# Bit hashes of q and k: four 128-row products in one bank, or eight 64-row products in two banks

## The chip, the cores and the metric

The kernel runs on one core of one Trainium2 chip. Five engines share that core's on-chip memory (SBUF) and accumulator memory (PSUM, eight banks on 128 partitions): TensorE (PE in the profile, with its weight loads shown apart as PEld), VectorE (DVE), ScalarE (ACT), GpSimd (POOL) and SyncE (SP), which here only starts transfers. Each engine runs its own instructions in order, and engines wait for each other on semaphores. The metric is the device time of one execution, in microseconds (us); lower is better.

## What is computed

Three layers follow each other: attention with hashed buckets on 2 x 8 heads of 768 rows and 64 columns, a soft mixture of 8 experts, and a feed-forward layer of 512 x 2048 x 512. The change touches the attention:

```python
q_bits = (np.einsum('bhsd,dk->bhsk', q, proj) > 0).astype(np.int64)
k_bits = (np.einsum('bhsd,dk->bhsk', k, proj) > 0).astype(np.int64)
powers = 2 ** np.arange(n_bits)
mask = np.sum(q_bits * powers, axis=-1)[:, :, :, None] == np.sum(k_bits * powers, axis=-1)[:, :, None, :]
scores = scale * np.matmul(q, k.transpose(0, 1, 3, 2))
scores = np.where(mask, scores, -1000000000.0)
...
attn = np.exp(scores)
attn = attn / (np.sum(attn, axis=-1, keepdims=True) + 1e-09)
return np.matmul(attn, v)
```

`proj` is 64 x 6, so a hash is six signs of six products with a row of q or k. All arithmetic is in float32.

## The kernel before

**One head at a time, six tiles each.** The 16 heads are worked through in order (m = 0 to 15; head 0 and the last three are written out, the others are a loop of two heads per turn). A head has 768 query rows, in six tiles (p = 0 to 5) of 128. For each tile there are four steps: TensorE makes the scores (`scores`, line 559: four products, each of 384 columns, with q and k split in a rounded part and a rest, and with the bits of the hash as 32 further rows, which push unequal buckets far away); VectorE finds the extreme of each row (`mins`, L968, then two tiny steps, L970 and L973); ScalarE makes the exponentials (`exps`, L846, which ends with a read of the row sums); TensorE turns the 128 x 768 result over in six transposes (`transpose_probs`, L575, three to a bank), and ScalarE or VectorE copies each bank out (L840, L961).

**The order on TensorE** in the body of head m, for each p: wait for the exponentials of tile p; scores of the tile two further on (for p = 4 and 5 these are tiles 0 and 1 of head m + 1); transposes of tile p. Between them lie, at p = 0 and p = 2, the two halves of the product with v of the head before (`times_v`, L585), at p = 3 the turning back of its result (`transpose_o`, L594), and at p = 4 the hashes of head m + 2 (`hashes`, L555). After the turning back, VectorE scales the result into `x_sb` (`scale_o`, L993) and adds one to the semaphore `x_scaled`.

**The hashes.** The host lays q and k out twice: `both` holds, for w = 0 (q) and w = 1 (k), the 64 rows of the head on partitions 0 to 63 and the same 64 rows again on partitions 64 to 127. `proj_w` is 128 x 32 with proj in its upper 64 rows and zeros in the lower 64, so the second copy counts for nothing in the hash. Four products of 384 columns write the four quarters (32 partitions each) of one PSUM bank, bank 7. float32 products are issued as two passes each, so the trace shows eight. VectorE turns the bank into bits (`take_hashes`, L978, then `hash_taken`), GpSimd scales them (L508), and four small transfers place them for the scores of head m + 2.

**The banks.** Scores lie in banks 0 to 3, the transposes in 4 and 5, the product with v (`o_ps`) in bank 6, the hashes in bank 7.

**The opening.** Heads 0 and 1 are hashed before any scores; their bits are taken by VectorE, and those of head 0 are placed by ScalarE (L871, four steps) before the first scores. Some products of ones (`warm`, L550) fill TensorE's gaps.

Of the kernel before, what the change touches and what calls it, by code (L numbers as in the profile page):

```python
# [25 lines left out]
ALU = mybir.AluOpType  # L26
# [7 lines left out]
DMA = 16  # L34


def kernel_program(nc, qk, v, consts, phi, w1, w2, w_in, w_out, out):
    B, H, _, _, S = qk.shape
    D = v.shape[3] // (S // 128)
# [6 lines left out]
    TILES = S // P  # L46
# [19 lines left out]
    with ExitStack() as ctx:  # L66
# [118 lines left out]
        s_ps = [ps[:, 2 * w:2 * w + 2, 0:HC] for w in range(2)]  # L185
        ring = [ps[:, 4 + b, 0:HC] for b in range(2)]
        o_ps = ps[:, 6, 0:HC]
        hash_ps = ps[:, 7, 0:HC]


        ones_set = sem("ones_set")
# [354 lines left out]
        def _(pe):  # L546
# [5 lines left out]
            def hashes(src):  # L552

                for j in range(NQ):
                    last = nc.tensor.matmul(hash_ps[j * QUAD:(j + 1) * QUAD, :], proj_w,  # L555
                                            src[:, j % 2, (j // 2) * HC:(j // 2 + 1) * HC], start=True, stop=True)
                last.then_inc(hash_ready, 1)

            def scores(m, r, p):
# [6 lines left out]
                                                start=(a is stack_a1), stop=(a is stack_a2))  # L566
                last.then_inc(scores_ready, 1)

            def transpose_probs(m, p):
                for b in range(2):  # L570
                    if not isinstance(m, int) or m * TILES + p > 0:
                        pe.wait_ge(t_taken[b], m * TILES + p)
                    for j in range(HALF):
                        kt = b * HALF + j
                        last = nc.tensor.transpose(ring[b][:, j * P:(j + 1) * P], probs[:, p % 2, kt * P:(kt + 1) * P],  # L575
                                                   ident[:, :])
                    last.then_inc(t_ready[b], 1)

            def times_v(m, r, b):

                pe.wait_ge(t_taken[b], m * TILES + TILES)
                for kt in range(b * HALF, (b + 1) * HALF):
                    for x in range(2):
                        at = place(r, HALF * x)
                        last = nc.tensor.matmul(o_ps[x * D:(x + 1) * D, :], nat_v[:, r, kt, :],  # L585
                                                probs_t[:, at:at + HALF, kt, :],
                                                start=(kt == 0), stop=(kt == TILES - 1))
                if b == 1:
                    last.then_inc(o_ready, 1)
# [24 lines left out]
            def body(m, r, k):  # L614
                for p in range(TILES):
                    if p == TILES - 2 and within(m, 1):

                        pe.wait_ge(q_low, m + 2)
                        pe.wait_ge(k_low, m + 2)
                        pe.wait_ge(k_again, m + 2)  # L620
                        pe.wait_ge(bits_in[1 - r], (k + 1) * NQ * DMA)
                    pe.wait_ge(probs_ready, m * TILES + p + 1)
                    if p + 2 < TILES or within(m, 1):
                        scores(*target(m, r, k, p))
                    transpose_probs(m, p)
                    if p == 0 and within(m, -1):
                        pe.wait_ge(v_in[1 - r], (k + r) * DMA)
                        times_v(m - 1, 1 - r, 0)
                    if p == 2 and within(m, -1):
                        times_v(m - 1, 1 - r, 1)  # L630
                    if p == HALF and within(m, -1):
                        transpose_o(m - 1)
                    if p == TILES - 2 and within(m, 2):
                        pe.wait_ge(qk_in[r], (k + 2) * 2 * DMA)
                        pe.wait_ge(hash_taken, m + 2)
                        hashes(both)
                    if p == TILES - 1 and within(m, -1):
                        pe.wait_ge(x_scaled, m)

            heads(pe, body)  # L640
# [317 lines left out]
        def _(dve):  # L958
# [16 lines left out]

            def take_hashes():

                nc.vector.tensor_scalar(bits[:, :], hash_ps, 0.0, bit_less, ALU.is_gt, ALU.subtract)\  # L978
                    .then_inc(hash_taken, 1)

            def norm(m, r):
# [163 lines left out]
def laid_out(q, k, v, proj, slots):  # L1145

    b, h, s, d = q.shape
    tiles = s // P
    turned = lambda x: x.reshape(b, h, P, tiles, d).transpose(0, 1, 4, 3, 2).reshape(b, h, d, s)
    qk = np.stack([np.concatenate([turned(x)] * 2, axis=2) for x in (q, k)], axis=2)  # L1150
    bits = proj.shape[1]
    quad = P // 4
    consts = np.zeros((P, P + slots + quad + 4), np.float32)
    consts[:, 0:P] = np.eye(P)
    for j in range(P // slots):
        consts[j * slots:(j + 1) * slots, P:P + slots] = np.eye(slots)
    at = P + slots
    for c in (0, bits):
        consts[0:d, at + c:at + c + bits] = proj
    at += quad  # L1160
    scale = 1.0 / float(np.sqrt(d))
    consts[0:d, at], consts[d:, at] = 1.0, -scale
    consts[0:d, at + 1], consts[d:, at + 1] = -scale, 1.0
    for j in range(4):
        first = j * quad + (0 if j % 2 else bits)
        consts[first:first + bits, at + 2] = 1.0
        consts[j * quad:(j + 1) * quad, at + 3] = 1.0 if j % 2 else -BIG
    return {"qk": qk, "v": v.reshape(b, h, P, tiles * d), "consts": consts}
# [19 lines left out]
```

## Time and profile before

| what | us |
|---|---|
| median of 3 runs | 457.51 (456.2 to 457.57) |
| the profiled execution, its own time | 456.16 |
| its span, first to last instruction | 454.4 |
| TensorE busy | 439.9 (97%) |
| ScalarE busy | 241.7 (53%) |
| VectorE busy | 282.4 (62%) |
| GpSimd busy | 131.7 (29%) |

The attention fills the first 240 us or so of the span. "Idle" in a row is the time in which an engine did nothing ahead of that instruction, and the name behind the arrow is what released it. The ends of matmuls in the trace are modelled; their starts are observed. A group `x4` stands at the start of its first instruction. The view of the chain of waits goes back from the last instruction: at each step to what released it or to the instruction ahead of it on the same engine.

### The profile page before, as it was taken

The page shows a single profiled execution, that of the slowest core. Times are in us where ns is not written, and L with a number is a line of the kernel's source. Part 1 is how long each engine was busy: PE and PEld are TensorE (multiplying, and loading weights), DVE is VectorE, ACT ScalarE, POOL GpSimd, SP SyncE. Part 2 cuts the span into 40 slices and gives each one's busy share as a digit, 9 for nine tenths or more (in the row PEclk, how much of TensorE's full clock was granted, in tenths as well). Part 3 has the DMA queues.
Part 4 walks back from the last instruction along what each step waited for, and adds up shares of the span by engine and source line. Part 5 has one row for each costly group of instructions (what it writes and reads, how often), then busy time and mean ns, then how long its engine had stood idle before and what let it go on. Part 6 is the DMA issues. An engine that isn't in the chain of part 4 may idle for free.

```text
span 454.4 us, 7996 instructions
## 1 busy us (share of the span) xinstructions
PE 439.9 (97%) x2859; PEld 321.4 (71%) x2859; DVE 282.4 (62%) x595; ACT 241.7 (53%) x485; POOL 131.7 (29%) x101
## 2 busy tenths in 40 slices
PE   7799999999999999999989999898999999999997
PEld 5667777676776767677666654366888888888885
DVE  3876766777766777667652510129997576657661
ACT  6787877878778787777773311128332222222111
POOL 3567655676555775557000000000000000000000
PEclk9899999999999999999999999999999999999999
DMA  4553553445544455446628199990000200020002
GB/s 172 164 206 129 184 189 118 166 132 183 187 130 153 143 176 183 143 145 216 209 81 328 64 380 398 409 374 8 1 0 2 92 1 0 1 94 1 1 0 92
DMA packets 27496, 64.26 MB, mean 141 GB/s; under 512 B 2896, under 2 KB 6992, under 8 KB 26960
## 3 DMA queue, kind: packets, MB, share of 16 engines
q1 hardware_dynamic: 27184, 63.35, 39.8%
q10 hardware_dynamic: 288, 0.59, 0.4%
q8 instruction: 15, 0.25, 0.2%
q14 instruction: 9, 0.07, 0.0%
HBM read 57.84 MB, written 3.15 MB: 134 GB/s over the span
## 4 chain that ended last, share of the span: by engine, by line
PE 93%; ACT 3%; DVE 2%; DMA 1%; issue 1%; SPq 0%; ACTq 0%; DVEq 0%
PE ps L565 17%; PE ps L585 15%; PE ps L575 13%; PE ps L825 10%; PE ps L827 10%; PE ps L826 10%; PE ps L748 3%; PE ps L729 3%; PE ps L555 2%; PE ps L805 2%; PE ps L550 2%; PE ps L654 1%; ACT arena L846 1%; DMA arena<-in_qk 1%; PE ps L594 1%; DVE low_raw L968 1%
## 5 line engine op out<-in xcount | busy, mean ns | idle before, releaser
L968 DVE TENSOR_REDUCE low_raw<-ps 128x1 f32<-128x768 f32 x96 | 91.6, 954 | 56.6 <-PE ps L565 54.8
L846 ACT ACTIVATE arena<-ps,exp_bias,exp_scale 128x768 f32<-128x768 f32 x96 | 95.2, 991 | 17.6 <-DVE exp_bias L973 16.6
L565 PE MATMUL ps<-stack_b,stack_a 96*128 96x384 f32 (+1 forms) x384 | 92.7, 364 | 3.4 <-ACT arena L846 2.9
L840 ACT COPY arena<-ps 128x384 f32<-128x384 f32 x160 | 69.9, 478 | 32.3 <-PE ps L575 32.2
L565 PEld LDWEIGHTS ps<-stack_b,stack_a 96*128 96x128 f32 (+1 forms) x384 | 62.9, 190 | 31.8 <-ACT arena L846 17.9
L575 PE MATMUL ps<-const,arena 128*128 128x128 f32 x576 | 79.8, 275 | 1.3 <-ACT arena L840 1.3
L825 PE MATMUL ps<-w_high,g_high 128*128 128x512 f32 x192 | 74.9, 390 | 1.7 <-DVE g_low L1117 1.5
L826 PE MATMUL ps<-w_low,g_high 128*128 128x512 f32 x192 | 74.7, 389 | 0.0
L827 PE MATMUL ps<-w_high,g_low 128*128 128x512 f32 x192 | 74.7, 389 | 0.0
L575 PEld LDWEIGHTS ps<-const,arena 128*128 128x128 f32 x576 | 69.6, 141 | 5.2 <-ACT arena L846 1.5
L946 ACT ACTIVATE arena<-ps 128x512 f32<-128x512 f32 x48 | 28.3, 599 | 79.7 <-PE ps L805 79.7
L585 PE MATMUL ps<-arena 128*64 128x384 f32 x384 | 68.8, 494 | 0.0
L1127 DVE TENSOR_TENSOR arena<-ps,arena 128x512 f32<-128x512 f32 x48 | 33.0, 688 | 20.2 <-ACT arena L946 20.2
L585 PEld LDWEIGHTS ps<-arena 128*64 128x64 f32 x384 | 24.8, 136 | 28.5 <-issue 28.5
L825 PEld LDWEIGHTS ps<-w_high,g_high 128*128 128x128 f32 x192 | 36.0, 188 | 10.1 <-issue 2.7
L527 POOL TENSOR_TENSOR stack_a<-arena,const 128x768 fp32r<-128x768 f32 x14 | 20.5, 1467 | 72.9 <-PE ps L565 62.3
L827 PEld LDWEIGHTS ps<-w_high,g_low 128*128 128x128 f32 x192 | 36.0, 188 | 7.5
L826 PEld LDWEIGHTS ps<-w_low,g_high 128*128 128x128 f32 x192 | 36.0, 188 | 7.4
L1117 DVE TENSOR_TENSOR g_low<-arena,g_high 128x512 fp32r<-128x512 f32 x48 | 33.2, 693 | 1.7
L491 POOL TENSOR_TENSOR stack_a<-arena,stack_a 64x768 fp32r<-64x768 f32 x16 | 29.2, 1825 | 6.1 <-ACT stack_a L863 6.1
L502 POOL TENSOR_TENSOR stack_b<-arena,stack_b 64x768 fp32r<-64x768 f32 x15 | 27.2, 1815 | 1.2
L1115 DVE CAST g_high<-arena 128x512 fp32r<-128x512 f32 x48 | 20.5, 428 | 4.7
(110 smaller groups left out, 412.6 us busy)
## 6 DMA issues: line engine op xcount, KB each, us to landing
ring_lo<-in_moe_w SPq DMA_DIRECT2D x6, 2048.0 KB, 11.9
ring_lo<-in_moe_w SPq DMA_DIRECT2D x12, 1024.0 KB, 5.8
arena<-in_qk SPq DMA_DIRECT2D x31, 384.0 KB, 3.4
arena<-in_moe_w SPq DMA_DIRECT2D x3, 2048.0 KB, 8.2
out<-ring_lo SPq DMA_DIRECT2D x12, 256.0 KB, 2.1
arena<-in_v SPq DMA_DIRECT2D x15, 192.0 KB, 2.4
x_sb<-in_moe_w SPq DMA_DIRECT2D x1, 2048.0 KB, 8.9
ring_lo<-in_moe_w_in SPq DMA_DIRECT2D x1, 2048.0 KB, 22.1
```

The source lines that it names most:

```text
L491: nc.gpsimd.tensor_tensor(stack_a2[r][lower, :], src[lower, 0, :], stack_a1[r][lower, :], ALU.subtract)\
L565: last = nc.tensor.matmul(s_ps[p % 2][:, c, :], a[r][0:used, rows], b[r][0:used, cols], start=(a is stack_a1), stop=(a is stack_a2))
L575: last = nc.tensor.transpose(ring[b][:, j * P:(j + 1) * P], probs[:, p % 2, kt * P:(kt + 1) * P], ident[:, :])
L585: last = nc.tensor.matmul(o_ps[x * D:(x + 1) * D, :], nat_v[:, r, kt, :], probs_t[:, at:at + HALF, kt, :], start=(kt == 0), stop=(kt == TI ...
L825: nc.tensor.matmul(ps[:, 4 + tt, :], g_high[:, s % DEEP, rows], w_h, start=(fi == 0), stop=False)
L826: nc.tensor.matmul(ps[:, 4 + tt, :], g_high[:, s % DEEP, rows], w_l, start=False, stop=False)
L827: last = nc.tensor.matmul(ps[:, 4 + tt, :], g_low[:, s % DEEP, rows], w_h, start=False, stop=(fi == FC - 1))
L840: nc.scalar.copy(probs_t[:, place(r, p), b * HALF:(b + 1) * HALF, :], ring[b].rearrange("p (a s) -> p a s", a=HALF)).then_inc(t_taken[b], 1)
L846: nc.scalar.activation(probs[:, p % 2, :].rearrange("p (c s) -> p c s", c=2), s_ps[p % 2], ACT.Exp, bias=exp_bias[:, r, p:p + 1], scale=ex ...
L968: nc.vector.tensor_reduce(low, s_ps[p % 2], axis=AX.XY, op=ALU.min).then_inc(min_found, 1)
L1117: nc.vector.tensor_tensor(g_low[:, s % DEEP, :], gated[:, s % 2, :], g_high[:, s % DEEP, :], ALU.subtract)\
L1127: nc.vector.tensor_tensor(gated[:, s % 2, :], ps[:, fi % 4, :], sig[:, s % 4, :], ALU.mult)\
```

## The change

The second copy of q and k is put to use. `proj_w` now holds proj in its lower 64 rows too. Each of the four hash products is split in two: rows 0 to 63 (the first copy) take the first 192 of its 384 columns, rows 64 to 127 (the second copy) the last 192. The eight products lie in eight different 64 x 32 tiles of the array. The two of one quarter write the same 32 partitions and so go to two banks: the first to bank 6, the second to bank 7. Bank 6 is also `o_ps`, so two waits come with it: the hashes must wait until VectorE has scaled the result of head m - 1 out of bank 6 (`x_scaled`), and the product with v at p = 0 must wait until the hashes were taken (`hash_taken`). The waits ahead of the hashes are moved in front of the last of the six transposes of p = 4.

```diff
-        hash_ps = ps[:, 7, 0:HC]
+        hash_ps = ps[:, 6:8, 0:HC // 2]
...
                 for j in range(NQ):
-                    last = nc.tensor.matmul(hash_ps[j * QUAD:(j + 1) * QUAD, :], proj_w,
-                                            src[:, j % 2, (j // 2) * HC:(j // 2 + 1) * HC], start=True, stop=True)
+                    for y in range(2):
+                        rows = slice(y * D, (y + 1) * D)
+                        first = (j // 2) * HC + y * (HC // 2)
+                        last = nc.tensor.matmul(hash_ps[j * QUAD:(j + 1) * QUAD, y, :], proj_w[rows, :],
+                                                src[rows, j % 2, first:first + HC // 2], start=True, stop=True)
                 last.then_inc(hash_ready, 1)
...
-            def transpose_probs(m, p):
+            def transpose_probs(m, p, meanwhile=lambda: None):
...
                         kt = b * HALF + j
+                        if kt == TILES - 1:
+                            meanwhile()
...
-                    transpose_probs(m, p)
+                    hashing = p == TILES - 2 and within(m, 2)
+
+                    def hashes_can_run():
+                        if hashing:
+                            pe.wait_ge(qk_in[r], (k + 2) * 2 * DMA)
+                            pe.wait_ge(hash_taken, m + 2)
+                            if within(m, -1):
+                                pe.wait_ge(x_scaled, m)
+
+                    transpose_probs(m, p, hashes_can_run)
                     if p == 0 and within(m, -1):
                         pe.wait_ge(v_in[1 - r], (k + r) * DMA)
+                        pe.wait_ge(hash_taken, min(m + 2, HEADS) if isinstance(m, int) else m + 2)
                         times_v(m - 1, 1 - r, 0)
...
-                    if p == TILES - 2 and within(m, 2):
-                        pe.wait_ge(qk_in[r], (k + 2) * 2 * DMA)
-                        pe.wait_ge(hash_taken, m + 2)
+                    if hashing:
                         hashes(both)
-                    if p == TILES - 1 and within(m, -1):
+                    if p == TILES - 1 and within(m, -1) and not within(m, 2):
                         pe.wait_ge(x_scaled, m)
...
-                nc.vector.tensor_scalar(bits[:, :], hash_ps, 0.0, bit_less, ALU.is_gt, ALU.subtract)\
+                nc.vector.tensor_scalar(bits[:, :].rearrange("p (y n) -> p y n", y=2), hash_ps, 0.0, bit_less, ALU.is_gt, ALU.subtract)\
...
     for c in (0, bits):
         consts[0:d, at + c:at + c + bits] = proj
+        consts[d:2 * d, at + c:at + c + bits] = proj
```

Lines after the change stand three to thirteen further down (L555 becomes L558, L565 becomes L568, L575 becomes L580, L585 becomes L590). On TensorE, in the body of a head of the loop around p = 4, the kernel before has this order (`arena` is the copied exponentials or `both`, `const` holds proj and the identity):

```order
L575 MATMUL ps<-const,arena 128x128 [waits t_taken0]
L575 MATMUL ps<-const,arena 128x128 x2
L575 MATMUL ps<-const,arena 128x128 [waits t_taken1]
L575 MATMUL ps<-const,arena 128x128 x2
L634 ISA
L555 MATMUL ps<-arena,const 32x384 [waits hash_taken,qk_in1]
L555 MATMUL ps<-arena,const 32x384 x3
L622 REGISTER_ALU
L565 MATMUL ps<-stack_b_51,stack_a_49 128x384 [waits probs_ready]
```

and the changed kernel this one:

```order
L580 MATMUL ps<-const,arena 128x128 [waits t_taken0]
L580 MATMUL ps<-const,arena 128x128 x2
L580 MATMUL ps<-const,arena 128x128 [waits t_taken1]
L580 MATMUL ps<-const,arena 128x128
L634 ISA
L580 MATMUL ps<-const,arena 128x128 [waits x_scaled,hash_taken,qk_in1]
L558 MATMUL ps<-arena,const 32x192 x8
L627 REGISTER_ALU
L568 MATMUL ps<-stack_b_51,stack_a_49 128x384 [waits probs_ready]
```

The waits now stand on the sixth transpose, with one semaphore more, and eight products of half the width follow. On TensorE at p = 0 of the next body, between the transposes and the product with v, the kernel before has:

```order
L575 MATMUL ps<-const,arena 128x128 [waits t_taken1]
L575 MATMUL ps<-const,arena 128x128 x2
L627 ISA
L581 ISA [waits v_in0]
L585 MATMUL ps<-arena 64x384 [waits t_taken0]
L585 MATMUL ps<-arena 64x384 x5
```

and the changed kernel:

```order
L580 MATMUL ps<-const,arena 128x128 [waits t_taken1]
L580 MATMUL ps<-const,arena 128x128 x2
L641 ISA
L642 REGISTER_ALU [waits v_in0]
L586 ISA [waits hash_taken]
L590 MATMUL ps<-arena 64x384 [waits t_taken0]
L590 MATMUL ps<-arena 64x384 x5
```

One wait more stands ahead of the product with v. The instructions of the other engines keep their order.

## Rows read from the trace of the kernel before

**Rows 1.** The page: busy share of two engines, and the chain by engine

```profile
PE 439.9 (97%) x2859; PEld 321.4 (71%) x2859; DVE 282.4 (62%) x595; ACT 241.7 (53%) x485; POOL 131.7 (29%) x101
...
PE 93%; ACT 3%; DVE 2%; DMA 1%; issue 1%; SPq 0%; ACTq 0%; DVEq 0%
PE ps L565 17%; PE ps L585 15%; PE ps L575 13%; PE ps L825 10%; PE ps L827 10%; PE ps L826 10%; PE ps L748 3%; PE ps L729 3%; PE ps L555 2%; PE ps L805 2%; PE ps L550 2%; PE ps L654 1%; ACT arena L846 1%; DMA arena<-in_qk 1%; PE ps L594 1%; DVE low_raw L968 1%
```

**Rows 2.** Timeline of head 12, p = 3 to 5: start us, us, engine, line

```profile
189.16 0.96 PE L565 MATMUL ps<-stack_b,stack_a 128*128 128x384 f32 x4
...
190.16 0.96 DVE L968 TENSOR_REDUCE low_raw<-ps 128x1 f32<-128x768 f32 x1 [1.54 <-PE ps L565]
...
191.55 0.56 DVE L993 TENSOR_TENSOR x_sb<-ps,recip 128x384 f32 x1
191.59 0.99 ACT L846 ACTIVATE arena<-ps,exp_bias,exp_scale 128x768 f32<-128x768 f32 x1 [0.24 <-DVE exp_bias L973]
...
192.02 0.95 DVE L968 TENSOR_REDUCE low_raw<-ps 128x1 f32<-128x768 f32 x1
...
192.48 0.19 ACT L846 ACTIVATION_READ_ACCUMULATOR arena<-ps,exp_bias,exp_scale 128x1 f32 x1
192.58 0.85 ACT L840 COPY arena<-ps 128x384 f32<-128x384 f32 x2
...
193.19 0.21 DVE L973 TENSOR_SCALAR exp_bias<-low_raw,exp_scale 128x1 f32<-128x1 f32 x1
193.44 0.62 DVE L978 TENSOR_SCALAR bits<-ps,const 128x384 fp32r<-128x384 f32 x1
193.44 0.99 ACT L846 ACTIVATE arena<-ps,exp_bias,exp_scale 128x768 f32<-128x768 f32 x1
```

**Rows 3.** Timeline of TensorE around the hashes of the same head, narrow windows

```profile
192.20 0.27 PE L575 MATMUL ps<-const,arena 128*128 128x128 f32 x1
192.41 0.52 PE L555 MATMUL ps<-arena,const 128*32 128x384 f32 x3
...
192.75 0.51 PE L555 MATMUL ps<-arena,const 128*32 128x384 f32 x4
193.19 0.44 PE L565 MATMUL ps<-stack_b,stack_a 128*128 128x384 f32 x1
```

**Rows 4.** Timeline at p = 0 of heads 2 and 13

```profile
39.56 0.19 ACT L846 ACTIVATION_READ_ACCUMULATOR arena<-ps,exp_bias,exp_scale 128x1 f32 x1
...
39.80 0.19 PEld L565 LDWEIGHTS ps<-stack_b,stack_a 128*128 128x128 f32 x1
...
194.33 0.19 ACT L846 ACTIVATION_READ_ACCUMULATOR arena<-ps,exp_bias,exp_scale 128x1 f32 x1
...
194.57 0.19 PEld L565 LDWEIGHTS ps<-stack_b,stack_a 128*128 128x128 f32 x1
```

**Rows 5.** Timeline of head 14, whose body has no hashes, p = 3 to 0

```profile
217.30 0.97 PE L565 MATMUL ps<-stack_b,stack_a 128*128 128x384 f32 x4
...
220.94 0.97 PE L565 MATMUL ps<-stack_b,stack_a 128*128 128x384 f32 x4 [0.32 <-ACT arena L846]
...
222.79 0.41 PE L565 MATMUL ps<-stack_b,stack_a 128*128 128x384 f32 x1 [0.23 <-ACT arena L846]
```

**Rows 6.** Timeline at p = 0 of head 1

```profile
25.31 0.19 ACT L846 ACTIVATION_READ_ACCUMULATOR arena<-ps,exp_bias,exp_scale 128x1 f32 x1
...
25.62 0.19 PEld L565 LDWEIGHTS ps<-stack_b,stack_a 128*128 128x128 f32 x1
```

**Rows 7.** Timeline of the opening, first hashes to first scores

```profile
6.74 0.92 ACT L864 ACTIVATE stack_b<-arena,const 64x768 fp32r<-64x768 f32 x1
6.86 0.62 DVE L978 TENSOR_SCALAR bits<-ps,const 128x384 fp32r<-128x384 f32 x1 [0.32 <-PE ps L555]
...
10.31 0.41 PE L565 MATMUL ps<-stack_b,stack_a 128*128 128x384 f32 x1 [0.56 <-ACT stack_b L871]
```

**Rows 8.** Busy time by window: us, PE, PEld, DVE, ACT, POOL, granted clock, DMA

```profile
14.80:18.20 3.40, 3.40 (x17) 3.18 (x16) 2.62 (x5) 2.48 (x6) 1.00 (x2) 0.51 0.12 29
```

## The prediction

> **What bounds the kernel now.** I read the page first. TensorE is busy 97% of the span, and the chain of waits puts 93% of it on TensorE, 2% on the hashes of L555 [rows 1]. Taken alone this says that every microsecond saved in the hashes comes off the time. The page can't show one thing, though: whether another engine arrives at the same moment. For that I took the timeline of one head around its hashes and asked for each group of scores how long its trigger, the end of the read of the row sums on ScalarE, had been there before the weight load started.
>
> After the hashes the scores start at 193.19 [rows 3], while their exponentials were ready at 192.48 + 0.19 = 192.67 [rows 2]: 0.5 us of room. But at the next turn, p = 0 of head 13, the exponentials are ready at 194.33 + 0.19 = 194.52 and the weight load starts at 194.57, 0.05 later [rows 4]. The same 0.05 stands at head 2 (39.56 + 0.19 = 39.75 to 39.80), and at each of the twelve heads 2 to 13, of which these are the first and the last. A constant lag behind the same event is what a wait looks like. TensorE shows no idle time there because its last transpose before it started just 0.03 earlier, so the chain stays on TensorE. Two engines reach this point together.
>
> **Where ScalarE's side comes from.** From the scores at p = 3 (189.16) to those at p = 0 (194.58) it is 5.42 us. TensorE's side is scores, transposes, the turning back, scores, transposes, hashes, scores, transposes, back to back. The other side has no hash in it [rows 2]: the scores of 189.16 release VectorE at 190.16 (idle 1.54 before, so nothing older is carried along); its three steps end at 191.56; ScalarE's exponentials start at 191.59, the row sums begin at 192.48, the two copies run from 192.58 to 193.43, the next exponentials start at 193.44, and their row sums end at 194.52. VectorE gives a second limit of the same length: scale_o of L993 from 191.55, the extreme from 192.02, the last small step to 193.40, and 0.04 later these exponentials. So even shorter copies would not bring 194.52 forward. From p = 0 on to the next p = 3 TensorE is late by itself, and no hash lies there.
>
> **Part 1: the hash block gets shorter.** From the start of the last transpose (192.20) to the next scores (193.19) it takes 0.99 us: 0.21 to the first hash product, 0.34 from the first pass to the second, 0.44 from the second to the scores [rows 3]. The second figure is mostly columns, the third is a pass plus 0.10, and the first is 0.10 more than the step between transposes of 0.11. (The Trainium skill, TensorEngine Tiling (Array Packing), Key Properties, says that a change of the tiling mode drains the engine; without such a fixed part the halved columns would save 0.49 of the 0.99, with it less.) With half the columns side by side I get 0.21 + 0.17 + 0.17 + 0.10 = 0.65, and 0.03 for issuing eight products per pass where four start within 0.02. That is 0.68, or 0.31 saved. The other end of this cost is that nothing overlaps in the two halves of the rows: then both passes take their 0.34 again, plus the 0.03, and the block is 0.03 longer. No product in this trace shares its columns of the array with another by rows, so both ends stay open; I take 0.31, since the four products by columns do overlap here (three start in the one window at 192.41 and the next pass only at 192.75).
>
> **Part 2: the wait for x_scaled.** scale_o ends at 191.55 + 0.56 = 192.11 [rows 2]. The weights of the last transpose load about 0.11 before it starts, at 192.10. With the lag of 0.05 seen in [rows 4] the load can't start before 192.16, and the transpose and the hashes slip by 0.06. If the wait is an instruction of its own, by about as much again: 0.06 to 0.13, and I take 0.10. The second copy on ScalarE, which needs this last transpose, starts only in the second half of 192.58 to 193.43, some 0.7 after 192.20, so the slip is covered on that side; if that cover were gone, it would go straight into the path. Queued behind the waiting transpose are the hashes and the scores of p = 5, which have the room of 0.5 us named above.
>
> **Part 3: the other waits.** hash_taken at p = 0 is given by L978, at work from 193.44 to 194.06 [rows 2], and the product with v comes two steps after 194.58, so it costs nothing; one more wait instruction is worked off while the six transposes before it run. If this cover failed, it would be the lag of 0.05 in 13 heads, 0.7 us. The load of q and k and hash_taken ahead of the hashes are waited for one transpose earlier and were long there. VectorE reads two banks in one instruction of the same size: 0.62, and the extreme behind it, at the next scores, isn't late. GpSimd and SP keep their order; the bits of the hash can only come earlier, and are used a head later.
>
> **The sum in the loop.** TensorE reaches the scores of p = 5 0.31 - 0.10 = 0.21 us earlier, at 192.98, still behind its exponentials. Its last transpose before p = 0 then starts at 194.34 in place of 194.55. The exponentials are ready at 194.52 as before. So TensorE stands idle for 0.2 us, and the scores of p = 0 start at 194.57: gain 0.00 in each of the twelve heads. What is late next is ScalarE, with VectorE level. The trace holds a natural test. The body of head 14 has no hashes at all. There the step from p = 3 to p = 0 is 222.79 - 217.30 = 5.49, not shorter than the 5.42 with hashes, and TensorE idles 0.32 and 0.23 waiting for ScalarE [rows 5]. With the whole block gone nothing is gained; with a third of it gone nothing can be.
>
> **The rest.** In the body of head 0 TensorE is later than ScalarE at the next p = 0: ready at 25.50, load at 25.62 [rows 6], so 0.12 - 0.05 = 0.07 us can be gained, once. In the opening the first hashes release VectorE's L978 (idle 0.32 before it), which would end at about 7.2 in place of 7.48. But the bits go on through ScalarE, busy with L864 until 6.74 + 0.92 = 7.66, and the first scores wait for ScalarE [rows 7]. So nothing moves there. Sum: 456.16 - 0.07 = **456.1 us** against the profiled execution. This lies 1.35 below the median of the runs, which stand at two levels (456.2 and 457.5); added to the median, the forecast is **457.4 us**. Less than 0.3% (1.4 us) is about what a measurement of this kernel can't tell from no change.
>
> **Rivals.** *The gain arrives* (faster). For it speaks the chain of waits, which is all TensorE, and the 2% for L555. It needs the exponentials at 194.52 to come earlier too, by a link from the hashes to ScalarE or VectorE that I have not seen. Against it speak [rows 4, 5]. It would give 14 x 0.21 = 2.9 us, up to 14 x 0.31 = 4.3: 454.5 to 453.2, say 454.2 on the scale of the median. Chance 0.09.
>
> *The row halves don't overlap* (slower; the change doesn't do what it says). The two products of a quarter run one after the other, the block stays at 0.99 + 0.03, and the slip of 0.10 for x_scaled is paid without cover, as TensorE has no room at p = 0. Then p = 0 comes 0.13 later in thirteen heads, 1.7 us: 459.1 on the scale of the median, with 0.09 to 0.16 per head 458.6 to 459.5. It decides from where the block saves less than the slip. Against it speaks only that products by columns overlap here. (The Trainium skill, TensorE: Matmul & The Clock Gate, Part 3, says that row and column tiles compose and start a few nanoseconds apart; no row here shows it, and by that rule this rival falls away.) Chance 0.10.
>
> *The opening's clock*. TensorE's granted clock fell to 0.51 from 14.8 to 18.2 us [rows 8], after TensorE had stood idle much of the time before. Shorter hashes leave it idle longer before the first scores than the 0.56 of [rows 7]. One more such stretch would cost up to half of 3.4 us, one fewer would give as much: 455.7 or 459.1. The heads' idle 0.2 us at a time is shorter than the idle 0.32 and 0.23 of head 14. Chance 0.07, split evenly.
>
> **How the numbers follow.** The forecast, no change, has 0.74. Its own time is 456.1 to 457.9, by the two levels of the runs. The range of 8 in 10 takes in that, a slip of the parts by some tenths, and the near ends of the clock rival: 455.5 to 458.6. Faster by over 0.3%: 0.09, half of the clock, and 0.03 for the levels of the runs, together 0.15. Slower: 0.10, and little of the clock and the levels, 0.14. Same: 0.71.
>
> **What the changed profile would show.** Part 1: from the last transpose to the scores about 0.78 with the slip, the second pass 0.17 to 0.20 after the first. Part 2: the last transpose before the hashes 0.06 to 0.13 late. The sum: at p = 0 of heads 2 to 13 the weight load still 0.05 behind the row sums, and now TensorE idle about 0.2 before it, released by ScalarE's L846; the step p = 3 to p = 0 still 5.42; TensorE's busy time less by some 3 us while the span stays. I am wrong if that step falls below 5.4, or if the second pass starts 0.34 after the first and the step grows.

## The result, and the profile after

| | before | after |
|---|---|---|
| median of 22 runs each, side by side | 456.67 us (456.07 to 457.65) | 456.03 us (455.37 to 457.71) |
| profiled execution | 456.16 us, span 454.4 | 456.08 us, span 454.3 |

The ratio is 0.9982, with a 95% interval of 0.9974 to 0.9989. The gain of 0.64 us lies well inside the 0.3% that the prediction calls no change, but the interval leaves 1 out: it is a small gain and not none (0.64 us by the medians, 0.8 by the ratio). The two profiled executions show only 0.08 of it. The sections below answer two questions: why the loop, which holds most of the hash blocks, gives nothing, and where the 0.6 us come from.

The profile after first. The page, busy share by engine and the chain by engine, beside [rows 1]:

```profile
PE 439.3 (97%) x2987; PEld 322.4 (71%) x2987; DVE 281.8 (62%) x595; ACT 240.7 (53%) x485; POOL 131.6 (29%) x101
...
PE 92%; ACT 3%; DVE 2%; DMA 1%; issue 1%; SPq 0%; DVEq 0%; ACTq 0%
```

There are 128 more matmuls and weight loads, since each of 16 blocks has eight products for four and two passes for each, and nothing else can be read off. TensorE's share is as before, and the chain still gives it nearly everything. A reader of the page alone would not see that TensorE now waits in every head.

Head 12 shows that. This is the timeline of the changed kernel in narrow windows (start us, us, engine, line, operation), beside [rows 2], [rows 3] and the head 13 part of [rows 4]:

```profile
189.04 0.44 PE L568 MATMUL ps<-stack_b,stack_a 128*128 128x384 f32 x1
...
192.14 0.30 PE L580 MATMUL ps<-const,arena 128*128 128x128 f32 x1
192.37 0.56 PE L558 MATMUL ps<-arena,const 64*32 64x192 f32 x16
192.56 0.37 PE L558 MATMUL ps<-arena,const 64*32 64x192 f32 x8
192.86 0.44 PE L568 MATMUL ps<-stack_b,stack_a 128*128 128x384 f32 x1
...
194.22 0.27 PE L580 MATMUL ps<-const,arena 128*128 128x128 f32 x1
194.22 0.19 ACT L859 ACTIVATION_READ_ACCUMULATOR arena<-ps,exp_bias,exp_scale 128x1 f32 x1
...
194.47 0.30 PEld L568 LDWEIGHTS ps<-stack_b,stack_a 128*128 128x128 f32 x2 [0.21 <-ACT arena L859]
194.47 0.44 PE L568 MATMUL ps<-stack_b,stack_a 128*128 128x384 f32 x1
```

The row of eight at 192.56 is the second half of the sixteen above it. From the last transpose (192.14) to the next scores (192.86) the block takes 0.72 us where it took 0.99: 0.23, then 0.19 from the first pass to the second, then 0.30. The scores of p = 5 come 3.82 after those of p = 3, and came 4.03 after them: 0.21 earlier. The last transpose before p = 0 starts at 194.22, 5.18 after p = 3. Then TensorE waits: the row sums end at 194.22 + 0.19 = 194.41, and the scores start at 194.47, 5.43 after p = 3 where it was 5.42. Between that last transpose and the scores there were 0.03 us before, and there are 0.25 now. Over the twelve heads 2 to 13 the mean step from p = 3 to p = 0 is 5.43 in both kernels. All of the 0.21 has turned into waiting for ScalarE.

Where to see this on a whole profile is the view of the waits (engine, line, what it waited for: us in total, times, longest), over the loop, 26 to 208 us. Before:

```profile
PEld ps L565 <- ACT arena L846: 12.9, 21, 0.6
```

and after:

```profile
PEld ps L568 <- ACT arena L859: 14.4, 38, 0.6
```

There are 17 more waits. Twelve are the new ones at p = 0, 2.6 us in all. The other five are old waits of 0.6 us each that the view before puts down to `issue` (18 times before, 13 after). The total grew by 1.5 us only, because it is the idle time of the weight load, and at the 13 scores behind the hashes that fell from 0.62 to 0.30 us each. So the number of waits tells more here than their time.

### The profile page after: what moved, and what is told of

It reads as the page before. It is cut to its first block, busy times and chain, and to the rows that moved or that the text cites. A ratio compares the mean times of both kernels' runs of the same rounds, so it can differ in the third digit from the quotient of the medians.

```text
span 454.3 us, 8251 instructions
## 1 busy us (share of the span) xinstructions
PE 439.3 (97%) x2987; PEld 322.4 (71%) x2987; DVE 281.8 (62%) x595; ACT 240.7 (53%) x485; POOL 131.6 (29%) x101
## 4 chain that ended last, share of the span: by engine, by line
PE 92%; ACT 3%; DVE 2%; DMA 1%; issue 1%; SPq 0%; DVEq 0%; ACTq 0%
PE ps L568 17%; PE ps L590 15%; PE ps L580 13%; PE ps L838 10%; PE ps L840 10%; PE ps L839 10%; PE ps L761 3%; PE ps L742 3%; PE ps L818 2%; PE ps L550 2%; ACT arena L859 1%; PE ps L558 1%; PE ps L667 1%; DVE low_raw L981 1%; DMA arena<-in_qk 1%; PE ps L599 1%
## 5 line engine op out<-in xcount | busy, mean ns | idle before, releaser
L859 ACT ACTIVATE arena<-ps,exp_bias,exp_scale 128x768 f32<-128x768 f32 x96 | 95.2, 991 | 17.5 <-DVE exp_bias L986 14.8
L568 PE MATMUL ps<-stack_b,stack_a 96*128 96x384 f32 (+1 forms) x384 | 93.0, 364 | 3.9 <-ACT arena L859 2.8
L568 PEld LDWEIGHTS ps<-stack_b,stack_a 96*128 96x128 f32 (+1 forms) x384 | 63.0, 190 | 30.5 <-ACT arena L859 19.7
L580 PE MATMUL ps<-const,arena 128*128 128x128 f32 x576 | 80.8, 275 | 1.3 <-ACT arena L853 1.3
L580 PEld LDWEIGHTS ps<-const,arena 128*128 128x128 f32 x576 | 70.0, 141 | 6.5 <-ACT arena L859 1.5
L590 PE MATMUL ps<-arena 128*64 128x384 f32 x384 | 68.8, 494 | 0.0
L590 PEld LDWEIGHTS ps<-arena 128*64 128x64 f32 x384 | 24.8, 136 | 28.5 <-issue 28.5
```

The costliest lines, as they stand in the source:

```text
L568: last = nc.tensor.matmul(s_ps[p % 2][:, c, :], a[r][0:used, rows], b[r][0:used, cols], start=(a is stack_a1), stop=(a is stack_a2))
L859: nc.scalar.activation(probs[:, p % 2, :].rearrange("p (c s) -> p c s", c=2), s_ps[p % 2], ACT.Exp, bias=exp_bias[:, r, p:p + 1], scale=ex ...
```

## Experiments

Eleven variants and the changed kernel once more ran, in four groups, each group on a chip of its own with its own runs of the kernel before beside it (medians 456.72, 456.76, 456.34 and 456.70 us). Line numbers in a fence are those of that kernel.

### Is the loop bound by ScalarE? The block taken away, and each half of it alone

**The hashes of the loop left out.** One product of 32 columns keeps the signal going.

```diff
+            def hashes_left_out(src):
+                nc.tensor.matmul(hash_ps[0:QUAD, 0:QUAD], proj_w, src[:, 0, 0:QUAD], start=True, stop=True)\
+                    .then_inc(hash_ready, 1)
...
                         pe.wait_ge(hash_taken, m + 2)
-                        hashes(both)
+                        hashes_left_out(both)
```

> The kernel before, with the hashes in the loop of heads left out: one product of 32 columns stands in their place, so the bits of head 1 serve all later heads. TensorE's block from the last transpose to the scores falls from 0.99 to about 0.3 us. My theory (ScalarE and VectorE set the scores of p = 0): the step from the scores of p = 3 to those of p = 0 stays at 5.42 us, TensorE idles some 0.7 us ahead of them, and the time moves by 0.0 to -0.2 us. Rival (TensorE alone bounds the attention, as the chain of waits says): 14 x 0.7 = 9.8 us less, about 447.

Measured: 457.2 us beside 456.72 of the kernel before; ratio 1.0004 (0.9993 to 1.0014). Head 12 of it, timeline, p = 3, the small product, p = 5 and p = 0:

```profile
190.45 0.44 PE L570 MATMUL ps<-stack_b,stack_a 128*128 128x384 f32 x1
...
193.69 0.25 PE L561 MATMUL ps<-arena,const 128*32 128x32 f32 x2
194.02 0.44 PE L570 MATMUL ps<-stack_b,stack_a 128*128 128x384 f32 x1
...
195.38 0.27 PE L580 MATMUL ps<-const,arena 128*128 128x128 f32 x1
195.63 0.19 ACT L851 ACTIVATION_READ_ACCUMULATOR arena<-ps,exp_bias,exp_scale 128x1 f32 x1
...
195.87 0.44 PE L570 MATMUL ps<-stack_b,stack_a 128*128 128x384 f32 x1 [0.22 <-ACT arena L851]
```

The scores of p = 5 now come 3.57 after p = 3, 0.46 earlier than before, and those of p = 0 come 5.42 after it, as before. Of the 0.49 from the last transpose to them nearly all is waiting for ScalarE. Nearly the whole block is gone, and nothing is gained; the natural test of [rows 5] said the same.

**The waits of the change alone**, with the four old products in one bank (the diff is against the changed kernel).

```diff
-        hash_ps = ps[:, 6:8, 0:HC // 2]
+        hash_ps = ps[:, 7, 0:HC]
...
-                    for y in range(2):
-                        rows = slice(y * D, (y + 1) * D)
...
+                    last = nc.tensor.matmul(hash_ps[j * QUAD:(j + 1) * QUAD, :], proj_w,
+                                            src[:, j % 2, (j // 2) * HC:(j // 2 + 1) * HC], start=True, stop=True)
```

> The changed kernel with its waits, but with the old hashes: four products of 128 rows and 384 columns in bank 7. The last transpose ahead of the hashes slips by 0.06 us as in the changed kernel, and the block stays 0.99. My theory: TensorE had 0.00 to 0.02 us of room at p = 0, so 0.04 to 0.06 us go into each of 13 heads: +0.5 to +0.8 us against the kernel before. Rival (the slip is covered like the gain): 0.

Measured: 457.53 us beside 456.72, ratio 1.0016 (1.0005 to 1.0027). The step from p = 3 to p = 0 grew from 5.432 to 5.498 on average, and its last transpose now starts 0.03 before the scores, so this kernel is bound by TensorE there. 0.066 in 13 heads is 0.86 us, and the medians differ by 0.81. (The other part of a head is about 0.01 shorter in this profile, so from head 1 to head 13 the scores at p = 0 lose 0.66: 168.93 before, 169.59 here.) This is the price of the wait for `x_scaled` when nothing covers it: real, and about two thirds of the 0.10 that the prediction took. In the changed kernel the shorter block covers it.

**Sixty-four rows, but one copy**: the waits of the change, four products on the first copy alone, each of 384 columns, in bank 7 (again against the changed kernel).

```diff
-        hash_ps = ps[:, 6:8, 0:HC // 2]
+        hash_ps = ps[:, 7, 0:HC]
...
-                        last = nc.tensor.matmul(hash_ps[j * QUAD:(j + 1) * QUAD, y, :], proj_w[rows, :],
-                                                src[rows, j % 2, first:first + HC // 2], start=True, stop=True)
+                    last = nc.tensor.matmul(hash_ps[j * QUAD:(j + 1) * QUAD, :], proj_w[0:D, :],
+                                            src[0:D, j % 2, (j // 2) * HC:(j // 2 + 1) * HC], start=True, stop=True)
```

> The changed kernel with four hash products of 64 rows and 384 columns in bank 7, that is, the rows' half alone and nothing beside it by rows. Theory: a product of 64 rows streams its columns as long as one of 128, so the passes stand 0.35 us apart, the block is 0.98, and the time is that of the run with the waits only, +0.5 to +0.8. Rival (64-row tiles are quicker by themselves): passes 0.19 apart and the time of the changed kernel.

Measured: 458.09 us beside 456.72, ratio 1.0035 (1.0018 to 1.0051). Its head 12, timeline, hashes and the scores of p = 5:

```profile
193.10 0.85 PE L555 MATMUL ps<-arena,const 64*32 64x384 f32 x8
...
193.88 0.44 PE L565 MATMUL ps<-stack_b,stack_a 128*128 128x384 f32 x1
```

The eight passes take 0.85 and the scores follow 0.78 after their start, exactly as with 128 rows (192.41 to 193.19 in [rows 3]). So 64-row tiles aren't quicker in themselves. The 0.27 of the change comes from the two halves of the rows running side by side, each with half of the columns. The step from p = 3 to p = 0 is 5.493, that of the kernel with the waits alone. Its median is 0.56 above that kernel's, though, and its runs reach up to 460.85; the profile, from one of its quickest executions, doesn't show why, and I leave this open.

### The limit behind it moved away

ScalarE's part of the p = 3 to p = 0 step was shortened in both kernels: for p = 0 of heads 1 to 15 only half of the exponentials is computed (384 of 768 columns), the rest of the probabilities being left as it was.

```diff
                 act.wait_ge(min_ready, g + 1)
+                if p == 0 and not (isinstance(m, int) and m == 0):
+                    nc.scalar.activation(probs[:, 0, 0:HC], s_ps[0][:, 0, :], ACT.Exp, ...)
+                    return
```

> The kernel before, where the exponentials of tile 0 of heads 1 to 15 are made for 384 of the 768 columns (the other half of the tile is left as it was). That takes about 0.4 us off the side of ScalarE and VectorE at p = 0 and nothing off TensorE. Theory: TensorE had 0.00 to 0.02 us of room there, so the kernel before gains only that, -0.1 to -0.5 us. Rival (ScalarE bounds more than this point): over 1 us less.

> The changed kernel with the same half of the exponentials of tile 0 left out. Theory: now TensorE decides at p = 0, and the 0.22 us per head that it idled come out as time: 13 x 0.22 = 2.9 us less than the changed kernel, about 453.2, and 2.5 to 3 us less than the kernel before with the same cut. Rival (the shorter hashes give nothing even where TensorE decides): the two kernels with the cut are level.

Measured, beside 456.76: with the old hashes 455.95 us, ratio 0.9983 (0.9972 to 0.9994); with the new ones 451.9, ratio 0.9892 (0.9876 to 0.9908), from 5 runs. Old hashes, head 12, p = 3 and then the transposes and the scores of p = 0:

```profile
189.26 0.44 PE L565 MATMUL ps<-stack_b,stack_a 128*128 128x384 f32 x1
...
194.11 0.82 PE L575 MATMUL ps<-const,arena 128*128 128x128 f32 x6
194.12 0.19 ACT L847 ACTIVATION_READ_ACCUMULATOR arena<-ps,exp_bias,exp_scale 128x1 f32 x1
...
194.68 0.42 PE L565 MATMUL ps<-stack_b,stack_a 128*128 128x384 f32 x1
```

New hashes, the same places:

```profile
185.41 0.44 PE L568 MATMUL ps<-stack_b,stack_a 128*128 128x384 f32 x1
...
190.03 0.82 PE L580 MATMUL ps<-const,arena 128*128 128x128 f32 x6
...
190.26 0.19 ACT L860 ACTIVATION_READ_ACCUMULATOR arena<-ps,exp_bias,exp_scale 128x1 f32 x1
...
190.60 0.42 PE L568 MATMUL ps<-stack_b,stack_a 128*128 128x384 f32 x1
```

In both the row sums end some 0.15 to 0.4 before the scores, so TensorE is the limit. The step is 5.42 with the old hashes, for which TensorE and ScalarE were level before, and 5.19 with the new ones. The period of a head falls from 14.045 to 13.831, by 0.214, which is the 0.27 of the block less the 0.06 of the slip. Thirteen times 0.214 are 2.8 us. So the gain of the blocks is real and waits only for ScalarE and VectorE to get out of the way. (The Trainium skill, TensorEngine Tiling (Array Packing), PSUM Bottleneck, says that tiling speeds up TensorE but not the emptying of PSUM, which may become the bound; this case agrees in part: TensorE now waits 0.2 us per head for ScalarE, whose exponentials read the scores out of PSUM, but it is not the emptying of the tiled products' own banks that it waits for.) The medians differ by 4.05, more than 2.8. In the two profiles 1.53 us of the difference lie before the scores of head 1 (24.60 and 26.14), where the opening differs and the kernel with the old hashes had a second stretch at TensorE's lower clock, from 15.5 to 18.9, that the other lacked (mean granted clock 0.996 and 1.000).

### Where the 0.6 us come from: the opening or the loop

The new hashes in the opening alone (the blocks of heads 0 and 1), and in the loop alone. Both kernels hold both versions of `hashes` and `take_hashes` and choose at the call. For the opening alone:

```diff
-            hashes(both)
+            hashes(both, wide=False)
             warm(3, 5)
...
-            hashes(both_second)
+            hashes(both_second, wide=False)
```

For the loop alone, `wide=False` stands at the hashes of the loop instead (that diff is against the changed kernel).

> The new hashes for heads 0 and 1 alone; in the loop the old products of 128 rows and their old waits (both halves of the rows count there, which doubles each sum and leaves its sign). Theory: the medians moved in the opening, so this one shows the -0.6 us of the changed kernel, or most of it. Rival (the loop gives it, 14 times a few hundredths): 0.

> The new hashes in the loop, with their waits; heads 0 and 1 hashed by the old products in bank 7. Theory: 0.0 to -0.1 us against the kernel before (0.07 us from head 1's p = 0 and nothing from the other heads). Rival (the loop gives the change of the medians): -0.6.

Measured, beside 456.76: the opening alone 456.06, ratio 0.9984 (0.9972 to 0.9996); the loop alone 456.9, ratio 1.0007 (0.9996 to 1.0017). The loop gives nothing, and the opening gives all of it, as far as these intervals tell. The changed kernel once more, in the first group: 455.92 beside 456.72, ratio 0.998 (0.9971 to 0.999).

> The changed kernel once more, unaltered, beside the others. Theory: the loop gives nothing, and what the medians showed (456.03 against 456.67, -0.6) comes from the opening, where the granted clock decides between two levels. Expected: -0.1 to -0.9 against the kernel before, and the share of runs with a mean granted clock of 0.996 smaller than in the kernel before.

The profiles of these two kernels show how. This is TensorE in the opening with the old hashes there (loop alone), from its timeline:

```profile
5.97 1.51 PE L557 MATMUL ps<-arena,const 128*32 128x384 f32 x8 [1.62 <-DMA arena<-in_qk]
...
7.41 2.50 PE L551 MATMUL ps<-ones 128*128 128x128 f32 x10
7.54 0.62 DVE L998 TENSOR_SCALAR bits<-ps,const 128x384 fp32r<-128x384 f32 x1 [0.97 <-PE ps L557]
...
8.19 0.61 ACT L890 ACTIVATE stack_a<-bits,const 32x384 fp32r<-32x384 f32 x1 [0.50 <-DVE bits L998]
...
9.84 1.09 PE L557 MATMUL ps<-arena,const 128*32 128x384 f32 x8
```

and with the new ones (opening alone):

```profile
5.79 0.90 PE L564 MATMUL ps<-arena,const 64*32 64x192 f32 x16 [1.44 <-DMA arena<-in_qk]
...
6.62 2.50 PE L551 MATMUL ps<-ones 128*128 128x128 f32 x10
...
9.05 0.89 PE L564 MATMUL ps<-arena,const 64*32 64x192 f32 x16
```

The same ten matmuls with ones take 2.50 here and took 1.38 in the profiled executions of both kernels: TensorE is at the lower of its two levels (1.2 GHz). In these two profiles the record of the granted clock begins only with its rise at 10.4 us and a window ahead of it reads 1.00, so the level there is read from the durations. The clock itself is recorded where it falls within the opening, as in the kernel with the waits alone, by window (us, PE, PEld, DVE, ACT, POOL, granted clock, DMA):

```profile
8.00:10.30 2.30, 2.30 (x13) 0.84 (x12) 1.71 (x1) 2.24 (x5) 1.34 (x2) 0.50 0.00 0
```

At that 0.50 the second block of old hashes takes 1.51 (from 8.75), and so does the first block above, where it is 0.85 at full clock. At this length it is what the others wait for: VectorE stands idle 0.97 for the hashes where [rows 7] shows 0.32, ScalarE 0.50 for the bits, and TensorE itself never stops. The chain of waits from 5 us on (start us, us, what), old hashes:

```profile
5.97 1.51 PE ps L557 x8
7.48 2.43 PE ps L551 x10
9.91 1.02 PE ps L557 x8
10.93 0.86 PE ps L551 x6
11.79 0.72 PE ps L574 x4
```

and new:

```profile
5.79 0.90 PE ps L564 x16
6.69 2.43 PE ps L551 x10
9.12 0.82 PE ps L564 x16
9.94 1.10 PE ps L551 x6
11.05 0.72 PE ps L574 x4
```

In both, hashes and ones stand in a row on TensorE up to the scores. The first block is 0.61 shorter and the second 0.20; the ones at the end are 0.24 longer, since the clock rises at the same moment, 10.4 us, and more of them lie before it. The scores' entry in the chain comes 0.74 earlier, of which 0.18 is an earlier arrival of q and k. The spans are 454.9 and 454.2: what is won here stays to the end.

There are fourteen profiles. Ten of them, by what the opening did, with the time from the start of the first hashes to the first scores:

| TensorE in the opening | old products | new products |
|---|---|---|
| full clock throughout | 4.37 (before), 4.37 (64 rows) | 4.37 (after) |
| lower level in the first block or the second | 5.37, 5.58, 5.13, 4.93 (mean 5.25) | 4.49, 5.01, 4.59 (mean 4.70) |

(Left out are the four kernels below, whose openings were changed.) At full clock nothing is gained, as the prediction said. At the lower level the new blocks save 0.55 us on the means. The clock rises at different moments in these seven profiles (8.6 to 10.8 us), and the step depends on that too; the pair above, with the rise at 10.4 in both, is the cleaner comparison and gives 5.58 - 5.01 = 0.57. Eleven of the fourteen profiles show the lower level, so most executions seem to be of that kind; as an estimate, eleven fourteenths of 0.55 are 0.43 of the 0.64. The first profiles of the two kernels both are of the other kind. That kind is not free of the lower level: it comes later, from about 14.8 to 18.2 us [rows 8], and in the profile before it takes 4.40 us from the scores at 13.86 to those at 18.26, where the profiles without a stretch there take 3.64.

### Two more tries on the opening

**Four ones fewer** behind the first hashes, `warm(3, 5)` to `warm(3, 1)`, in either kernel, to see whether the ones on the chain cost what they take.

```diff
             hashes(both)
-            warm(3, 5)
+            warm(3, 1)
```

> The kernel before with one product of ones behind the first hashes in place of five. Theory of the opening: in executions where TensorE is still at its lower clock there, hashes, products of ones and hashes in one row on TensorE set the first scores (10 passes of ones took 2.43 us in the run with the new hashes in the loop only); with 8 passes less the chain falls back to ScalarE's four steps, and the time falls by 0.4 to 0.8 us at the median, to about the changed kernel's. Rival: the ones keep the clock, and without them it rises later: slower by 0.5 to 1.5 us.

> The changed kernel with the same cut of the ones. Theory: only the part of the opening that the shorter hashes left is still to be had, 0.0 to 0.5 us less than the changed kernel, and the two kernels with the cut stand within 0.3 us of each other, since with the cut the hashes are off the path of the opening. Rival (a later rise of the clock): slower than the changed kernel by 0.5 to 1.5 us.

Measured, beside 456.34: old hashes 456.55, ratio 0.9999 (0.9987 to 1.001), no change; new hashes 456.9, ratio 1.001 (0.9999 to 1.0021), 0.9 to 1.0 us above the medians of the changed kernel, which come from other groups. Neither of the expected falls came; for the second kernel the rival's 0.5 to 1.5 us did. TensorE there, timeline:

```profile
8.13 0.90 PE L558 MATMUL ps<-arena,const 64*32 64x192 f32 x16 [0.48 <-DMA arena<-in_qk]
8.96 1.65 PE L550 MATMUL ps<-ones 128*128 128x128 f32 x6
10.40 2.90 PE L568 MATMUL ps<-stack_b,stack_a 128*128 128x384 f32 x8
```

The eight score products take 2.90 where they take 1.64 in the changed kernel: TensorE, which stood idle 0.48 before the second block, was still at the lower level when the scores came. So in this opening the ones can't simply be cut: what was saved on them was lost on scores at the lower level. This is read from one profile, of an execution at 456.16 us, among the quicker of this kernel. In the old kernel's profile the first scores do wait for ScalarE again, 4.85 after the first hashes, as the theory had it, and yet the median didn't fall; why is not shown.

**The second block of hashes later**, between the scores of tile 0 and of tile 1 of head 0, in either kernel. This takes it off the way to the first scores, without the new products.

```diff
-            pe.wait_ge(hash_taken, 1)
-            pe.wait_ge(qk_in[1], 2 * DMA)
-            hashes(both_second)
             warm(3, 3)
...
             scores(0, 0, 0)
+            pe.wait_ge(hash_taken, 1)
+            pe.wait_ge(qk_in[1], 2 * DMA)
+            hashes(both_second)
             scores(0, 0, 1)
```

> The kernel before, with the hashes of head 1 moved from ahead of the first scores to between the scores of tiles 0 and 1 of head 0, where TensorE idles soon after. All products of ones stay. Theory of the opening: where the clock is low there, TensorE's row of hashes, ones and hashes sets the first scores; without the second hashes in it (0.8 to 1.5 us) the first scores come at 10.3 to 10.8 in place of 11.1 to 11.6, and the median falls by 0.4 to 0.8 us, to the changed kernel's or below. Rival (the opening moved only by the later stretches of low clock, which come by chance of phase): no change, or slower by a later rise of the clock.

> The changed kernel with the same move. Theory: what its shorter hashes left in the opening at the low clock (0.5 to 0.9 us in the executions concerned) comes off: 0.2 to 0.5 us less than the changed kernel at the median, 455.4 to 455.7, and 0.0 to 0.3 us less than the kernel before with the same move. Rival (ones and hashes ahead of the first scores are needed for the rise of the clock, as the run with fewer ones showed): slower than the changed kernel by 0.3 to 1.0 us.

Measured, beside 456.7: old hashes 455.81, ratio 0.9983 (0.9972 to 0.9994); new hashes 456.36, ratio 0.9989 (0.9977 to 1.0001). TensorE with the old ones:

```profile
5.67 1.51 PE L555 MATMUL ps<-arena,const 128*32 128x384 f32 x8 [1.32 <-DMA arena<-in_qk]
7.11 2.75 PE L550 MATMUL ps<-ones 128*128 128x128 f32 x16
10.52 0.95 PE L565 MATMUL ps<-stack_b,stack_a 128*128 128x384 f32 x4 [0.66 <-ACT stack_b L871]
11.39 0.85 PE L555 MATMUL ps<-arena,const 128*32 128x384 f32 x8
```

The old products, moved, gain what the new ones gain in their place. From the first hashes to the first scores it is 4.85 here, where the old order has 5.25 on the mean, and the scores wait for ScalarE again (idle 0.66): the second block is off the way, the first is still on it. That fits the reading that the hashes in front of the first scores are what costs. With both together there is no further gain, and the forecast of 455.4 to 455.7 missed: four of its twelve runs are at 455.1 to 455.3, but six at 456.5 to 456.7 show a mean granted clock of 0.992, and its interval reaches 1. No kernel that computes everything is clearly quicker than the changed one.

## Why the prediction was right, and where it was not

The forecast was 456.1 for the profiled execution and 457.4 for the median, no change; measured were 456.08 and 456.03. The loop's account was right by its mechanism. That the profiled execution was hit to 0.02 us is partly luck: both profiled executions had their opening at full clock, where the step that failed costs nothing.

**Part 1, the block: right mechanism, size off by 0.04.** Forecast 0.68, measured 0.72. The second pass starts 0.19 after the first (forecast 0.17 to 0.20), but the entry takes 0.23, not 0.21, and the exit 0.30, which is a pass and 0.11, where 0.27 was forecast. The rival that the halves of the rows don't overlap falls, and the kernel with 64 rows and one copy shows what passes without that overlap look like. (The Trainium skill, TensorE: Matmul & The Clock Gate, Part 3, says that tiles of different rows and columns run at once; the trace agrees, with 0.19 for eight products of 192 columns in place of 0.34 for four of 384.) The fixed parts at entry and exit didn't shrink with the columns.

**Part 2, `x_scaled`: right.** The last transpose starts 0.06 late, the lower end of 0.06 to 0.13. I took 0.10. The two errors, 0.04 too much gain and 0.04 too much slip, cancel: the scores of p = 5 come the forecast 0.21 earlier.

**Part 3, the other waits: right.** No step after p = 0 grew beyond what two profiles differ by: from p = 0 to the next p = 3 it is 8.646 before and 8.661 after, on average.

**The sum in the loop: right, and shown three ways.** The last transpose before p = 0 starts 5.18 after p = 3, as worked out; TensorE waits the 0.2; the step stays. Taking the hashes away gains nothing, the new hashes in the loop alone gain nothing, and only with ScalarE's side shortened do they bring 0.21 per head. The rival that the gain arrives falls.

**Head 1: right.** Its scores at p = 0 now wait for ScalarE too. In the changed kernel's timeline the row sums end at 25.14 + 0.19 = 25.33 and the load follows 0.06 later, where 0.12 lay between in [rows 6]:

```profile
25.14 0.19 ACT L859 ACTIVATION_READ_ACCUMULATOR arena<-ps,exp_bias,exp_scale 128x1 f32 x1
...
25.39 0.30 PEld L568 LDWEIGHTS ps<-stack_b,stack_a 128*128 128x128 f32 x2 [0.21 <-ACT arena L859]
```

**The opening: wrong.** The step that failed is "So nothing moves there". It was read from [rows 7], one execution in which the clock was up before the first hashes, and it holds for such executions only (4.37 and 4.37). The shift of 0.14 in the first scores between the two kernels' profiles is the arrival of q and k (5.94 and 5.80). In most executions the ones and hashes run at the lower level, the hashes are on the way to the first scores, and 0.55 us are won. The rival on the opening's clock looked at the right place and asked the wrong thing: whether a stretch at the lower level would be added or lost. It should have asked what the block costs at that level. 1.51 against 0.90 could have been bounded from twice the 0.85 of the block.

**The median: the offset was wrong.** 1.35 was added for a median of 457.51 from three runs. The 22 runs beside the changed kernel have a median of 456.67, 0.84 lower. Together with the 0.64 of the opening, less the 0.07 that the forecast had, this is the difference between 457.4 and 456.03.

**A sign that would not have worked.** I named TensorE's busy time as 3 us less. It fell by 0.6. Every transpose is recorded as 0.27 us long, although the next one starts 0.11 later. The record of the last one (194.22 to 194.49) therefore covers the 0.25 us up to the scores, and the idle time behind it doesn't show on TensorE. With the block left out, where 0.49 lies between them, 0.22 shows. The number of waits for ScalarE showed it, from 21 to 38 in the loop, of which twelve are the new ones.

**Open.** It is open why the changed kernel and the one with the new hashes in the opening alone show a mean granted clock of 0.996 in only 9 of 22 and 4 of 11, and in 4 of 12 runs, where the kernel before has 28 of 35 and the one with the loop alone 9 of 12. Both the 0.55 of the opening and fewer such stretches may be in the 0.64; the runs don't separate them. They do point to the second: of the 110 runs of the kernel before in the four groups, 37 have a mean clock of 0.996 and lie above 456.7 us, and of the 45 runs of the changed kernel and of the one with the new hashes in the opening alone only two. The one profile of about such a run (loop's hashes left out, 457.52) is at the lower level in the opening and again from 16.6 to 20.0 us. Why that would be rarer with the new hashes no run shows. Nor do the runs tell what the 64-row kernel's upper runs are.

## What to carry to other kernels

When the chain of waits lies on one engine and that engine has no idle time, look at each trigger whether another engine arrives at a constant small distance before it. Here 0.05 us at each of twelve heads told that half a microsecond of TensorE's work per head was worth nothing, and the body without that work confirmed it. Before saying that a phase is bound by one engine, ask at which clock level it was recorded; the opening of a kernel is to be costed at both, and a median of three runs that stand at two levels is no base to add a forecast to.

## What the runs showed of the hardware

- Two products on different halves of the rows and the same columns of the array, into two banks, do run side by side in float32: sixteen passes of 192 columns in 0.56 us, eight of 384 in 0.85. Products on 64 rows are as slow as those on 128.
- Going from 128 x 128 weights to 128 x 32 or 64 x 32 and back costs a fixed part. The first such product starts 0.20 to 0.23 after the transpose before it, where transposes follow each other in 0.11: that was 0.21 for the old block, 0.23 for the new one, and 0.20 for the single product of 32 columns. On the way back the scores start 0.10 to 0.11 later than the pass itself takes.
- The hashes and ones of the opening ran, wholly or in part, at the lower clock level in 11 of 14 profiles. Ten matmuls of 128 columns took 2.50 us there and 1.38 at full clock, and the level differed between executions of kernels whose opening is the same.
